# Four edits in one kernel: the decay product of k on GpSimd, older-state products on four quarters of the array, constants in pieces, and the exit of the routing rounds

## The chip, the cores and the metric

The kernel runs on one core of one Trainium2 chip. The time is the device time of one execution in microseconds (us), the median of the runs. A core has five engines that run side by side: TensorE (PE in the profile), VectorE (DVE), ScalarE (ACT), GpSimd (POOL) and SyncE (SP), whose queue issues most transfers.

## The reference

Three layers, one after the other, on 3072 tokens (4 sequences of 768) of 384 numbers (8 heads of 48):

```
f = sigmoid(f_logit)                      # attention, per sequence and head
for t: state = f[t][:, None] * state + outer(k[t], v[t]); y[t] = q[t] @ state
logits = y @ w_gate                       # 8 experts, 384 tokens each
# (token, expert) pairs by falling logit: a pair is taken if the token is free and the expert not full
out[tokens of e] = relu(y[tokens of e] @ w1[e]) @ w2[e]
h = out @ w_in;  result = (h * cos(h)) @ w_out
```

## The kernel before

**Attention.** The state is not stepped through time. A sequence is cut into 6 chunks (NC) of 128 times (C), so there are 24 chunks. Inside a chunk, q and k are stored turned, head dimension by time: 4 pairs of heads j (NP), the two heads a of a pair on partitions 0 to 47 and 64 to 111. For each chunk n:

- ScalarE makes f by a tanh and a scaled copy (lines 749 to 761).
- VectorE (`decays`, line 977) makes `after`, the product of all decays behind a time, by a scan that runs backwards and takes its start values from `seed` in PSUM; its reciprocal for the whole chunk; and `b`, the product up to a time over the total, by a second scan. Then (`scaled`, line 988) kt = k * after and qt = q * b.
- TensorE (`body`, line 1286) multiplies kt with qt to scores (line 1306), one product for each head, 48 rows deep; turns kt (line 1318); and multiplies turned kt with v to the update u (line 1331). VectorE masks the scores with `causal` into `at` (line 1021), one operation for each a.
- y of chunk n has two terms that are summed in PSUM: `inside` (line 1260), masked scores times v, and `earlier` (line 1275), the decayed older state `sdec` times qt: 8 products of 48 by 48 by 128, whose inputs and outputs lie on the same half of the partitions, so on two of the array's four quarters.
- GpSimd (lines 680 to 697) copies the chunk's total decay out of `after`, adds u to the older state and multiplies by the total (`sdec`).
- ScalarE copies y out of PSUM, TensorE turns it back and multiplies with the gate in one product (`turn_y`, line 1249), and ScalarE copies y and the logits' parts out.

Each engine does its part in program order. VectorE's order in step n is: `after`, reciprocal and `b` of chunk n+1, two masks of chunk n, kt and qt of chunk n+1. TensorE's order is: `inside` and `earlier` of chunk n-1, scores and turns of chunk n, `turn_y` of chunk n-1, update of chunk n. ScalarE's order in step n (line 799) is: copy of y of n-1, a piece of the first expert's weights rounded, turned k, y and logits of n-1, the update u, then tanh and f of chunk n+2, and the piece negated. `after` exists once, so the next scan waits for kt of the chunk before and for GpSimd's copy of the total (line 981). f exists once too and waits for the scan `b` before it (line 759).

GpSimd also makes the constants of the routing in blocks of many tiny operations, each waiting for the one before: `route_constants` after chunk 3, `levels` after chunk 5, `coarse_constants` after chunk 7, `next_constants` after chunk 9 (lines 698 to 705).

**Routing.** All choices are found by rounds. VectorE's `prepare` (line 1062) marks each token's best expert (`propose`, line 1054), spreads the values, counts proposals and writes `go_on`, two registers' worth of "another round". TensorE turns the values (`turn_v`, line 1351), VectorE and ScalarE count values above a threshold (lines 1115 and 868), TensorE sums the answers (`next_search`, line 1394), and `reject` (line 1134) strikes out tokens. The loop itself is in `rounds` (line 427): an engine reads one register of `go_on`, loops while it is positive, and then reads the other for a second kind of round. TensorE multiplies identities as fillers (`warm`, line 1347). There are three rounds of the first kind, none of the second. After the last round VectorE copies the choices by row, scans them, gets an offset from TensorE (line 1413), and makes each token's place; one-hots `ohl` (line 1194) times `ohh` on TensorE give the tokens' indices.

**Experts.** GpSimd gathers 3 tiles of tokens (line 725), TensorE turns them behind fillers (lines 1441 to 1455), and the experts' products follow (line 1433), three for each pair of operands. Nothing in this part changes.

## Time and profile before

| | us |
|---|---|
| median of 3 runs | 857.15 (854.55 to 861.82) |
| the profiled execution | 856.74 |
| its span, first to last instruction | 855.0 |
| attention, to the end of the logits | 152.0 |
| routing, to the end of the one-hot products | 73.45 |
| index, gather and first turns | 9.5 |
| experts | 620.05 |

Over the span TensorE is busy for 789.9 us (92%), VectorE for 488.2 (57%), ScalarE for 468.3 (55%) and GpSimd for 125.9 (15%). The mean granted clock of TensorE is 0.966 of full speed. The shares are means over stages with different limits, so each stage has to be read by itself. A timeline's durations overlap a little: the start of the next operation says how much of an engine's time one takes.

### The profile page before, as it was taken

The page shows a single profiled execution, that of the slowest core. Times are in us where ns is not written, and L with a number is a line of the kernel's source. Part 1 is how long each engine was busy: PE and PEld are TensorE (multiplying, and loading weights), DVE is VectorE, ACT ScalarE, POOL GpSimd, SP SyncE. Part 2 cuts the span into 40 slices and gives each one's busy share as a digit, 9 for nine tenths or more (in the row PEclk, how much of TensorE's full clock was granted, in tenths as well). Part 3 has the DMA queues.
Part 4 walks back from the last instruction along what each step waited for, and adds up shares of the span by engine and source line. Part 5 has one row for each costly group of instructions (what it writes and reads, how often), then busy time and mean ns, then how long its engine had stood idle before and what let it go on. Part 6 is the DMA issues. An engine that isn't in the chain of part 4 may idle for free.

```text
span 855.0 us, 15375 instructions
## 1 busy us (share of the span) xinstructions
PE 789.9 (92%) x5556; PEld 766.1 (90%) x5556; DVE 488.2 (57%) x952; ACT 468.3 (55%) x884; POOL 125.9 (15%) x201
## 2 busy tenths in 40 slices
PE   5887989578699999999999999999999999999995
PEld 4776877467599999999999999999999999999995
DVE  7997998777426633661564266255517634661662
ACT  4665776544617832862594277249417833852542
POOL 1564323000200120002011101200020120001001
PEclk9998999776799999999999999999999999999998
DMA  9986894960264524071443417143432714160000
GB/s 225 275 238 175 248 241 121 296 136 0 50 156 147 103 74 162 19 144 56 147 78 78 130 63 147 55 147 61 86 104 98 142 60 147 31 116 28 1 1 28
DMA packets 27800, 98.65 MB, mean 115 GB/s; under 512 B 4400, under 2 KB 7472, under 8 KB 25840
## 3 DMA queue, kind: packets, MB, share of 16 engines
q0 software_dynamic: 8480, 40.90, 22.7%
q1 hardware_dynamic: 19280, 57.24, 22.2%
q8 instruction: 23, 0.38, 0.2%
q14 instruction: 17, 0.14, 0.1%
HBM read 88.68 MB, written 9.44 MB: 115 GB/s over the span
## 4 chain that ended last, share of the span: by engine, by line
PE 76%; DVE 5%; issue 1%; ACT 1%; POOL 0%; DVEq 0%; ACTq 0%
PE ps L1435 23%; PE ps L1437 23%; PE ps L1436 23%; PE ps L1360 2%; PE ps L1430 1%; PE ps L1442 1%; ACT junk L868 1%; PE ps L1349 0%; DVE junk L1115 0%; DVE ohl L1194 0%; DVE junk L1094 0%; PE ps L1257 0%; DVE Vx L1068 0%; DVE qt L995 0%; DVE at L1021 0%
## 5 line engine op out<-in xcount | busy, mean ns | idle before, releaser
L1435 PE MATMUL ps<-m_hi,w_hi 128*128 128x384 f32 x384 | 130.8, 341 | 0.2 <-DVE m_lo L1219 0.2
L1437 PE MATMUL ps<-w_hi,h_lo 128*128 128x384 f32 x384 | 129.7, 338 | 0.0
L1436 PE MATMUL ps<-w_lo,h_hi 128*128 128x384 f32 x384 | 129.3, 337 | 0.0
L1436 PE MATMUL ps<-m_lo,w_hi 128*128 128x384 f32 x384 | 129.1, 336 | 0.0
L1437 PE MATMUL ps<-m_hi,w_lo 128*128 128x384 f32 x384 | 129.0, 336 | 0.0
L1435 PE MATMUL ps<-w_hi,h_hi 128*128 128x384 f32 x384 | 128.9, 336 | 0.0
L1206 DVE SCALAR_TENSOR_TENSOR h_lo<-ps,h_hi 128x384 fp32r<-128x384 f32 x64 | 35.7, 558 | 152.0 <-ACT h_hi L894 152.0
L894 ACT ACTIVATE h_hi<-ps 128x384 fp32r<-128x384 f32 x64 | 31.5, 492 | 145.6 <-PE ps L1437 145.6
L1226 DVE TENSOR_TENSOR h_lo<-turn,h_hi 128x384 fp32r<-128x384 f32 x128 | 71.0, 555 | 57.6 <-ACT h_hi L917 57.6
L927 ACT ACTIVATE turn<-ps,quarter 128x384 f32<-128x384 f32 x128 | 73.8, 577 | 46.2 <-PE ps L1437 46.1
L921 ACT ACTIVATE turn<-turn 128x384 f32<-128x384 f32 x128 | 67.6, 528 | 42.6 <-DVE turn L1236 42.6
L1230 DVE TENSOR_TENSOR turn<-ps,turn 128x384 f32<-128x384 f32 x128 | 71.1, 555 | 13.8 <-ACT turn L921 5.0
L1236 DVE TENSOR_TENSOR turn<-turn,whole 128x384 f32<-128x384 f32 x128 | 71.5, 559 | 4.4
L1435 PEld LDWEIGHTS ps<-m_hi,w_hi 128*128 128x128 f32 x384 | 72.1, 188 | 1.3 <-issue 0.5
L1234 DVE TENSOR_SCALAR whole<-turn 128x384 f32<-128x384 f32 x128 | 46.4, 362 | 46.6 <-ACT turn L927 46.6
L1435 PEld LDWEIGHTS ps<-w_hi,h_hi 128*128 128x128 f32 x384 | 72.1, 188 | 0.1
L1436 PEld LDWEIGHTS ps<-m_lo,w_hi 128*128 128x128 f32 x384 | 72.2, 188 | 0.0
L1436 PEld LDWEIGHTS ps<-w_lo,h_hi 128*128 128x128 f32 x384 | 72.1, 188 | 0.0
L1437 PEld LDWEIGHTS ps<-m_hi,w_lo 128*128 128x128 f32 x384 | 72.1, 188 | 0.0
L1437 PEld LDWEIGHTS ps<-w_hi,h_lo 128*128 128x128 f32 x384 | 72.0, 188 | 0.0
L917 ACT CAST h_hi<-turn 128x384 fp32r<-128x384 f32 x128 | 65.2, 509 | 10.2 <-DVE turn L1230 10.2
L1435 PE MATMUL ps<-x_hi,w_hi 128*128 128x384 f32 x192 | 64.4, 335 | 0.2 <-DVE x_lo L1202 0.2
(237 smaller groups left out, 1534.8 us busy)
## 6 DMA issues: line engine op xcount, KB each, us to landing
w_lo<-in_w_dram POOLq DMA_DIRECT2D x16, 1536.0 KB, 11.3
w_raw<-in_w_dram SPq DMA_DIRECT2D x14, 1536.0 KB, 6.9
zqk<-in_zqk_dram SPq DMA_DIRECT2D x42, 192.0 KB, 3.7
vin<-in_vpad_dram SPq DMA_DIRECT2D x24, 256.0 KB, 4.2
w_raw<-in_wfirst_dram SPq DMA_DIRECT2D x24, 256.0 KB, 4.6
w_lo<-in_wfirst_dram POOLq DMA_DIRECT2D x2, 3072.0 KB, 25.2
x_rows<-y SPq DMA_DIRECT2D x24, 192.0 KB, 4.0
zqk<-in_zqk_dram SPq DMA_DIRECT2D x42, 96.0 KB, 4.0
```

What stands on the lines that cost most here:

```text
L894: nc.scalar.activation(h_hi[:, m % G, :], hid[m % NB], ACT.Relu).then_inc(hi_done, 1)
L917: nc.scalar.copy(h_hi[:, m % G, :], turn[:, m % G, :]).then_inc(hi_done, 1)
L921: nc.scalar.activation(turn[:, m % G, :], turn[:, m % G, :], ACT.Sin, scale=TWO_PI_BELOW).then_inc(cos_set, 1)
L927: nc.scalar.activation(turn[:, m % G, :], hid[m % NB], ACT.Identity, bias=quarter[:, 0:1], scale=1.0 / TWO_PI).then_inc(turn_set, 1)
L1206: nc.vector.scalar_tensor_tensor(h_lo[:, m % G, :], hid[m % NB], 0.0, h_hi[:, m % G, :].bitcast(F32), ALU.max, ALU.subtract).then_inc(lo_d ...
L1226: nc.vector.tensor_tensor(h_lo[:, m % G, :], turn[:, m % G, :], h_hi[:, m % G, :].bitcast(F32), ALU.subtract).then_inc(lo_done, 1)
L1230: nc.vector.tensor_tensor(turn[:, m % G, :], hid[m % NB], turn[:, m % G, :], ALU.mult).then_inc(g_set, 1)
L1234: nc.vector.tensor_scalar(whole[:, s % 2, :], turn[:, m % G, :], ROUND, ROUND, ALU.add, ALU.subtract).then_inc(whole_set, 1)
L1236: nc.vector.tensor_tensor(turn[:, m % G, :], turn[:, m % G, :], whole[:, s % 2, :], ALU.subtract).then_inc(frac_set, 1)
L1435: nc.tensor.matmul(out, w[0], x[0], start=first, stop=False)
L1436: nc.tensor.matmul(out, w[0], x[1], start=False, stop=False)
L1437: return nc.tensor.matmul(out, w[1], x[0], start=False, stop=last)
```

## The change

- kt is made by GpSimd, after the copy of the total, and from chunk 2 on also after the scan `b` and behind a piece of constants; GpSimd's state update of the same step waits for qt. TensorE and the load of q and k wait for kt as well.
- In the odd pairs of heads the two heads change places in the layout of f_logit, q and k (a line on the host), while v and y keep theirs. So `earlier` uses all four quarters of the array; y of even and odd pairs lies in two PSUM banks. `seed` goes to one bank as bf16, and other PSUM tiles move.
- `route_constants` runs before the first chunk; `levels`, and the two other blocks cut into eight functions, run at chunks 0 to 7, ahead of kt.
- In the routing: one scan and one step replace three steps of `propose`; the copy by row goes to ScalarE, and the scan and the offset are made in every round; both registers are read at once; 7 fillers (14 records in the trace) stand ahead of the search's wait; the count is multiplied after 4 turns and not 8; one-hots are 24 operations and not 3; and the first fillers before the tokens go from 16 to 10, those between tiles from 4 to 2.

The diff, cut to its core:

```diff
@@ constants
-    LEAST = 1e-20
+    LEAST = 2.0 ** -66
-    OH_PARTS = 3
-    WARM = 16
-    WARM_TOKENS = 4
+    OH_PART = 6
+    WARM_WAIT = 7
+    WARM = 10
+    WARM_TOKENS = 2
@@ PSUM
-        py = ps[:, 6, :]
-        py_last = ps[:, 0, :]
+        py = ps[:, 1:3, 0:2 * C]
+        py_last = ps[:, 3:5, 0:2 * C]
+        seed_pairs = ps[:, 0, 0:NP * (C + 1) // 2]
+        seed = ps[:, 0, :].bitcast(BF16)[:, 0:NP * (C + 1)].rearrange("p (j t) -> p j t", t=C + 1)
...
+        def half(j, a):
+
+            return a ^ (j % 2)
@@ rounds
-                eng.reg_load(go, go_on[0:1, kind:kind + 1])
-                with eng.While(lambda: eng.snap(go) > 0):
+                with eng.While(lambda: eng.snap(go[kind]) > 0):
...
-                    eng.reg_load(go, go_on[0:1, kind:kind + 1])
+                    ask()
@@ SP
                     sp.wait_ge(qt_done, n - SLOTS + 1)
+                    sp.wait_ge(kt_done, n - SLOTS + 1)
                     load_qk(n, s, D)
@@ GpSimd
+            route_constants()
             for n in range(NT):
                 pool.wait_ge(after_done, n + 1)
...
                 nc.gpsimd.tensor_copy(total[:, n % NC], after[:, :, 0]).then_inc(total_kept, 1)
+                if n == 0:
+                    levels()
+                if n == 1:
+                    coarse_starts()
+                    coarse_steps()
+                if n > 1:
+                    pool.wait_ge(b_done, n + 1)
+                if n == 2:
+                    coarse_groups()
+                if n == 3:
+                    next_starts()
+                if n == 4:
+                    next_steps()
+                if n == 5:
+                    next_groups()
+                if n == 6:
+                    next_bits()
+                if n == 7:
+                    next_ends()
+                s = n % NC % SLOTS
+                pool.wait_ge(qk_loaded[s], n // NC * (32 * NC // SLOTS) + 32 * (n % NC // SLOTS + 1))
+                if n > 0:
+                    pool.wait_ge(a_done, 2 * n)
+                nc.gpsimd.tensor_tensor(kt[:, n % 2, :, :], zqk[:, s, 2], after[:, :, 1:C + 1], ALU.mult).then_inc(kt_done, 1)
                 if n % NC:
                     b, c = n // NC, n % NC - 1
                     pool.wait_ge(u_copied, b * (NC - 1) + c + 1)
+                    pool.wait_ge(qt_done, n + 1)
...
-                if n == 3:
-                    route_constants()
-                if n == 5:
-                    levels()
-                if n == 7:
-                    coarse_constants()
-                if n == 9:
-                    next_constants()
@@ ScalarE
             def expand(r):
+                act.wait_ge(ch_set, r)
+                nc.scalar.copy(ch_rows[:], by_row(ch)).then_inc(rows_set, 1)
                 act.wait_ge(v_set, r)
@@ VectorE
-                nc.vector.tensor_tensor(kt[:, c % 2, :, :], zqk[:, c % SLOTS, 2], after[:, :, 1:C + 1], ALU.mult).then_inc(kt_done, 1)
                 nc.vector.tensor_tensor(qt[:, c % 2, :, :], zqk[:, c % SLOTS, 1], b[:, :, 1:C + 1], ALU.mult).then_inc(qt_done, 1)
...
-                then(nc.vector.tensor_tensor(eq[:], eq[:], over_tokens(eweight[:]), ALU.mult))
-                then(nc.vector.tensor_reduce(best[:, 1, :], eq[:], AX.X, ALU.max))
-                then(nc.vector.tensor_tensor(ch[:], eq[:], over_experts(best[:, 1, :]), ALU.is_equal))
+                then(nc.vector.tensor_tensor_scan(flat(nth), flat(by_token), flat(eq), 0.0, ALU.mult, ALU.add))
+                nc.vector.scalar_tensor_tensor(ch[:], nth[:], 1.0, eq[:], ALU.is_equal, ALU.mult).then_inc(ch_set, 1)
...
+                dve.wait_ge(rows_set, r)
+                    nc.vector.tensor_tensor_scan(flat(pre), flat(reset), flat(ch_rows), 0.0, ALU.mult, ALU.add).then_inc(last_set, 1)
...
-            for part_no in range(OH_PARTS):
...
+            for i in range(NT):
+                nc.vector.tensor_scalar(ohl[:, i, :], lanes[:], lane[:, i:i + 1], None, ALU.is_equal).then_inc(ohl_set, 1)
@@ TensorE
-                            r = slice(DP * a, DP * a + D)
-                            i = nc.tensor.matmul(out[r, j * C:(j + 1) * C], sdec[r, c % 2, j, :], qt[r, c % 2, j, :],
+                            r = slice(DP * half(j, a), DP * half(j, a) + D)
+                            i = nc.tensor.matmul(out[DP * a:DP * a + D, j % 2, j // 2 * C:(j // 2 + 1) * C], sdec[r, c % 2, j, :], qt[r, c % 2, j, :],
                                                  start=False, stop=True, skip_group_check=True)
...
+                    pe.wait_ge(kt_done, n + 1)
                     pe.wait_ge(qt_done, n + 1)
...
                 m.then_inc(v_turned, 1)
+                pe.wait_ge(last_set, r)
+                nc.tensor.matmul(off_ps, onerow[:], ebase[0:1, :], start=True, stop=False)
+                nc.tensor.matmul(off_ps, tri[:], pre[:, :, NT - 1], start=False, stop=True).then_inc(last_offset_done, 1)
                 pe.wait_ge(go_on_set, r)
...
             def next_search(r, own):
+                warm(WARM_WAIT)
                 pe.wait_ge(bit_set[0], own * NEXT_PASSES - (NEXT_PASSES - 1))
@@ host
+    zqk[:, :, 1::2] = zqk[:, :, 1::2, ::-1]
```

## Rows read from the trace of the kernel before

**Rows 1.** windows by stage: from:to, length, then busy time (instructions) by engine, clock, DMA.

```profile
5.60:137.93 132.33, 112.51 (x1533) 97.26 (x1534) 119.39 (x163) 86.92 (x185) 49.96 (x121) 0.97 0.88 233
...
152.00:225.45 73.45, 46.87 (x292) 42.64 (x293) 54.03 (x145) 37.77 (x68) 1.30 (x1) 0.72 0.47 119
...
234.95:855.00 620.05, 609.69 (x3519) 607.45 (x3519) 303.59 (x623) 328.57 (x603) 62.34 (x59) 0.99 0.36 90
```

**Rows 2.** the timeline, one undisturbed chunk: start, length, engine, line, what, idle before.

```profile
88.77 1.22 DVE L982 TENSOR_TENSOR_SCAN after<-f,ps 128x516 f32<-128x516 f32 x1
...
92.70 1.09 PE L1271 MATMUL ps<-at,vin 128*64 128x128 f32 x16 [0.50 <-DVE at L1021]
...
93.72 1.08 PE L1282 MATMUL ps<-qt,sdec 48*48 48x128 f32 x16
...
94.17 1.22 DVE L982 TENSOR_TENSOR_SCAN after<-f,ps 128x516 f32<-128x516 f32 x1
...
95.64 1.23 DVE L986 TENSOR_TENSOR_SCAN b<-f,over 128x516 f32<-128x516 f32 x1
...
97.28 0.67 PE L1331 MATMUL ps<-vin,ks 128*64 128x48 f32 x16
...
98.56 1.09 DVE L995 TENSOR_TENSOR qt<-zqk,b 128x512 f32<-128x512 f32 x1
...
99.57 1.22 DVE L982 TENSOR_TENSOR_SCAN after<-f,ps 128x516 f32<-128x516 f32 x1
```

**Rows 3.** windows of GpSimd's three constant blocks: length, busy (instructions), clock, DMA.

```profile
38.90:44.80 5.90, 4.86 (x15) 1.00 1.01 270
...
49.90:55.70 5.80, 4.67 (x13) 1.00 0.79 213
...
61.90:70.60 8.70, 7.16 (x20) 1.00 0.91 217
```

**Rows 4.** the timeline: first score product, first scans of chunks 2, 8 and 23.

```profile
9.86 2.08 PE L1306 MATMUL ps<-qt,kt 48*128 48x128 f32 x16 [9.86 <-DVE qt L995]
...
16.41 1.23 DVE L982 TENSOR_TENSOR_SCAN after<-f,ps 128x516 f32<-128x516 f32 x1 [1.69 <-ACT f L761]
...
50.37 1.22 DVE L982 TENSOR_TENSOR_SCAN after<-f,ps 128x516 f32<-128x516 f32 x1
...
137.85 1.22 DVE L982 TENSOR_TENSOR_SCAN after<-f,ps 128x516 f32<-128x516 f32 x1
```

**Rows 5.** groups by line, and the products of state by duration (min/median/max).

```profile
L641 POOL TENSOR_TENSOR group_next<-spread,group 128x128 bf16<-128x128 f32 x1 | 0.4, 426 | 0.1
...
L697 POOL TENSOR_TENSOR sdec<-state,total x20: 506/837/1308, 15.6 to 142.9; 128x192 f32<-128x192 f32 x20
```

**Rows 6.** the timeline of TensorE: turning the values, and four fillers, at either clock.

```profile
185.61 1.97 PE L1360 MATMUL ps<-ident,Vx 128*128 128x128 f32 x8 [0.36 <-DVE Vx L1068]
...
187.45 2.43 PE L1360 MATMUL ps<-ident,Vx 128*128 128x128 f32 x16
...
192.18 2.05 PE L1349 MATMUL ps<-ident 128*128 128x128 f32 x8
...
206.00 1.14 PE L1349 MATMUL ps<-ident 128*128 128x128 f32 x8
...
212.49 1.09 PE L1360 MATMUL ps<-ident,Vx 128*128 128x128 f32 x8 [0.36 <-DVE Vx L1068]
...
213.45 1.94 PE L1360 MATMUL ps<-ident,Vx 128*128 128x128 f32 x16
```

**Rows 7.** the timeline of VectorE: last choice, the exit from the rounds, the one-hots.

```profile
211.22 0.36 DVE L1060 TENSOR_TENSOR ch<-eq,best 128x192 f32<-128x192 f32 x1
...
216.68 0.33 DVE L1174 COPY ch_rows<-ch 128x192 f32<-128x192 f32 x1 [2.23 <-issue]
...
217.04 0.56 DVE L1176 TENSOR_TENSOR_SCAN pre<-reset,ch_rows 128x192 bf16<-128x192 f32 x1
...
221.37 3.49 DVE L1194 TENSOR_TENSOR ohl<-lanes,lane 128x1024 bf16<-128x1024 bf16 x3
```

More of the change, by code:

```diff
@@ L188, in build @@
         Lr = sb("Lr", [P, NT, E], where=route)
-        best = sb("best", [P, 2, NT], where=route)
+        best = sb("best", [P, NT], where=route)
+        nth = sb("nth", [P, NT, E], where=route)
+        by_token = sb("by_token", [P, NT, E], where=route)
         eq = sb("eq", [P, NT, E], where=route)
@@ L213, in build @@
         pos = sb("pos", [P, NT], where=route)
[L214 removed]
+        lane = sb("lane", [P, NT], where=route)
         first_row = sb("first_row", [P, NT], where=route)
@@ L765, in yT_over @@
                 act.wait_ge(y_done, n + 1)
-                nc.scalar.copy(yT[:].rearrange("p a t -> p (a t)"), py_last if final else py).then_inc(yT_copied, 1)
+                nc.scalar.copy(yT[:].rearrange("p a i t -> p a (i t)"), py_last if final else py).then_inc(yT_copied, 1)
             def y_over(bi, c, n):
@@ L1072, in prepare @@
                 dve.wait_ge(counted, r)
-                then(nc.vector.tensor_scalar(excess[:], cnt_ps[0:1, :], float(CAP), 0.0, ALU.subtract, ALU.max))
-                then(nc.vector.tensor_reduce(left[:, 0:1], excess[:], AX.X, ALU.add))
+                then(nc.vector.tensor_scalar(excess[:], cnt_ps[0:1, :], float(CAP), -float(E * CAP), ALU.max, ALU.add, accum_out=left[:, 0:1]))
                 nc.vector.scalar_tensor_tensor(go_on[:, 0:1], left[:, 0:1], left[:, 1:2], left[:, 0:1], ALU.not_equal, ALU.mult)
                 nc.vector.tensor_copy(go_on[:, 1:2], left[:, 0:1]).then_inc(go_on_set, 1)
+                dve.wait_ge(rows_set, r)
+                with nc.allow_low_precision("counts up to 24 are exact in bfloat16"):
+                    nc.vector.tensor_tensor_scan(flat(pre), flat(reset), flat(ch_rows), 0.0, ALU.mult, ALU.add).then_inc(last_set, 1)
                 dve.wait_ge(go_on_set, r)
-                then(nc.vector.tensor_copy(left[:, 1:2], left[:, 0:1]))
             then(nc.vector.memset(left[:], 0.0))
+            dve.wait_ge(by_token_set, 2)
             prepare(1)
@@ L1169, in _ @@
             before = steps[0]
-            rounds(dve, (coarse, fine))
+            last_round = rounds(dve, (coarse, fine))
             step_sem[0] = vc
@@ L1173, in _ @@
             steps[0] = 0
-            then(nc.vector.tensor_copy(ch_rows[:], by_row(ch)))
-            with nc.allow_low_precision("counts up to 24 are exact in bfloat16"):
-                nc.vector.tensor_tensor_scan(flat(pre), flat(reset), flat(ch_rows), 0.0, ALU.mult, ALU.add).then_inc(last_set, 1)
-            dve.wait_ge(last_set, 1)
-            dve.wait_ge(last_offset_done, 1)
+            dve.wait_ge(last_offset_done, last_round)
             then(nc.vector.tensor_tensor(place[:], pre[:].rearrange("p e i -> p i e"), over_tokens(off_ps), ALU.add))
@@ L1270, in inside @@
                     for a in range(2):
-                        i = nc.tensor.matmul(out[DP * a:DP * (a + 1), j * C:(j + 1) * C], vin[:, c % SLOTS, 2 * j + a, :], at[:, a, j, :],
-                                             start=(j == 0), stop=(c == 0), skip_group_check=True)
+                        i = nc.tensor.matmul(out[DP * a:DP * (a + 1), j % 2, j // 2 * C:(j // 2 + 1) * C], vin[:, c % SLOTS, 2 * j + a, :], at[:, half(j, a), j, :],
+                                             start=(j < 2), stop=(c == 0), skip_group_check=True)
                 return i
```

82 lines of the change are left out of this document (49 added, 33 removed).

## The prediction

> **What bounds the kernel now.** I read the stages first, then the chain, then one undisturbed chunk and the routing rounds. The stages [rows 1] show three parts. From 234.95 us on the experts keep TensorE busy for 609.69 of 620.05 us at clock 0.99, on products that the diff leaves alone; only 235 us are open. Up to 137.93 us the attention has VectorE busy for 119.39 of 132.33 us and TensorE for 112.51. The routing, 152 to 225.45 us, is a serial chain through VectorE, ScalarE and TensorE, with TensorE at clock 0.72.
>
> In the attention two things bind together. VectorE's own work is one: from the scan at 94.17 to that at 99.57 [rows 2] it has no gap. The other is a loop over two chunks: the scan at 88.77 leads to the decay-weighted scores, which release the inner products at 92.70; these, the older-state products at 93.72, the score products, turns and state update follow in order on TensorE up to 97.28; then ScalarE copies the update and makes the next f, and the scan at 99.57 can start. That is 10.80 us for two chunks, 5.40 each, the same as VectorE's. Shortening only one of the two therefore gives little. Nine chunks from 88.77 to 137.85 [rows 2, 4] average 5.45 us, batch ends included; the fifteen from 50.37 average 5.83, since the constants that GpSimd makes in blocks of 5.9, 5.8 and 8.7 us [rows 3] hold up the copy of the totals, for which the next scan waits.
>
> **Part one: kt on GpSimd.** VectorE loses its kt (0.69 us), and qt falls from 1.09 beside a GpSimd product [rows 2] to about 0.69, as both GpSimd products of the state are now held until qt is made. VectorE's cycle is then 5.40 less 0.6 (kt's pitch, from its start to qt's, a little under its duration) less 0.4, so 4.4 us. The loop has no kt in it and keeps its length.
> How long is kt on GpSimd? No row has it. A product of 128 elements took 0.426 us, one of 192 at best 0.506 [rows 5]. The difference gives 1.25 ns an element at the least, and for 512 about 0.9 us; twice that slope, as a product with two whole inputs is likely to need, gives 1.3. By the slowest row, 1.308 us for 192, it is 3.5; by the median, 0.837, 2.2. I take 1.3, since the change lets kt start when the scan b has ended, 2.7 us after its own cycle's first scan [rows 2], beside the masks, which read PSUM, and the slow rows lie beside scans and qt. It ends 4.0 us into the cycle, hidden behind masks and qt. Queued behind it on GpSimd are only the state and its decay, 1.1 us, due a cycle later; SP's load of q and k gets a wait on kt, over two chunks ahead of need.
> The Trainium skill (SBUF — State Buffer, section "SBUF: two separate sides") says that GpSimd and a VectorE operation with two SBUF inputs exclude each other for the whole instruction. The qt of 1.09 us [rows 2] agrees. By it qt would begin when kt ends, 0.1 us later than without it, inside the slack of 0.9.
>
> **Part two: older-state products on four quarters.** The 8 products took 1.00 us, 93.72 to the next start, as 16 records [rows 2]. The update at 97.28 has as many records of 48 columns and took 0.67, 42 ns a record. That is my floor for issue and weight load, so they fall to 0.67: 0.33 from the loop of two chunks, 0.17 a chunk. Bounds: 0 (they don't overlap more) to 0.5 (they halve). The Trainium skill (TensorEngine Tiling (Array Packing), section "Performance Considerations") gives some 60 cycles of overhead to each product, which lets them halve; by that the loop would give 0.25 a chunk, 1 us more in all.
> So the cycle becomes 5.28 us (5.45 less 0.17), and not VectorE's 4.4: 0.9 us of what VectorE gains turns into waiting for f.
>
> **Part three: constants in pieces, first on GpSimd's queue.** The route constants now run before the first total, between 3 and 5.3 us, free, since the first scan ends at 6.8 (the first product at 9.86 [rows 4] less kt, qt, b and the reciprocal). Then levels (5.9 us in the trace) stand ahead of the first kt. GpSimd waited for scans in there; I take 15% off each block, 5.0. The first product moves from 9.86 to 6.9+0.2+5.0+1.3 = 13.4, 3.5 later, and through the update and f of chunk 2 the scan at 16.41 moves to 19.95. The piece at chunk 1 (8 of 13 instructions, 3.0 us) ends within that. At chunks 2, 3 and 4 the pieces (5 instructions, 1.9; 6 of 20, 2.3; 4, 1.5) stand between b and kt, and the next scan waits for kt: cycles of 2.75+piece+1.3, so 6.0, 6.35 and 5.6. Those of chunks 5 to 7 (0.8 to 1.0) fit in 5.28. The scan of chunk 8 starts at 53.7 against 50.37, 3.3 late. From there fifteen cycles of 5.28 take 79.2 us against 87.5 before: the scan of the last chunk starts 5.0 us early. Without the 15% it is 3.0; with pieces at half, 7.5.
> At the end qt is reached 0.5 earlier without kt, and one set of older products is 0.33 shorter on the path: 0.9 with the last chunk's.
> The seed of the scan in bf16, the new banks and the moved copies have the same sizes and count nothing; the scan may change by some ns, and a slower one would add to both loops.
>
> **Part four: routing.** Its searches stall TensorE, and its clock drops to 1.2 GHz: the turning of the values took 4.27 us at the low level (185.61 to 189.88) and 2.90 at the high one (212.49 to 215.39) [rows 6]; four fillers took 2.05 and 1.14. The change puts 7 fillers ahead of each wait for a search's first answer: 14 records, 2.0 us at the high level, 3.6 at the low, against a counting of 2.2. If they keep the clock up, each of three looping rounds gains 1.1 (1.37 in the worst), and one gains 1.2 more around its fillers. TensorE has now 0.5 us of offsets and 2.0 of fillers before it looks, 0.3 later than the answer: 0.8 lost in three. The choice swaps three steps of 0.39 (0.36 [rows 7] and its pitch) for a scan of 0.6 and one step: 0.2 in each of five. Rounds: 3.3+1.2+0.6-0.8 = 4.3, and 0.4 for the other two choices; the coarse search comes out even.
> Exit: today VectorE waits 2.23 us, then copies 0.37, scans 0.57 and gets the offset, 3.5 us from 214.45 to 217.95. With both registers read at once and scan and copy done earlier, the offset is there at 215.9 (the turning's end and 0.5): 1.9 gained. The scan inside each round is hidden behind the turning.
> One-hots: 3.49 us for three [rows 7] become 24 small ones. They were 0.145 us a tile; at twice that rate they take 1.75, at the 0.33 of the 192-column copy [rows 7] scaled to 128 columns 5.3. I take 0.11 a tile, 2.7 in all, nearer the first as the one-hots are dense bf16 rows now: 0.7 gained, bounds 1.7 gained and 1.8 lost. Half of the fillers between token tiles goes, 0.57 by [rows 6]; the first ten-filler burst ends before the tokens land. Total of this part: 4.3+0.4+1.9+0.7+0.6 = 7.9.
>
> **Sum.** 5.0+0.9+7.9 = 13.8 us off the profiled execution's 856.74 us (span 855.0, 1.7 around it), which is 0.4 under the median of 857.15: **843 us**.
>
> **Rivals.**
> *The fillers don't hold the clock.* For: the clock fell here after gaps of 2 us, and turning waits remain. Then 3.6 us of fillers stand in front of answers due in 2.2: 2.0 lost in each of three rounds and 3 in the coarse search, 9, and the 4.5 of clock isn't gained: 843+13.5 = 856 in full, 850 if half. Against: the gaps that are filled are the longest. Chance 0.15.
> *VectorE's relief counts in full.* If f is made earlier than the loop says, cycles go to TensorE's own, 5.25 (92.70 to 97.95 [rows 2]) less 0.33, 4.9: 15 times 0.38, 837. The loop's rows speak against it. Chance 0.12.
> *The quarters don't overlap.* No row shows products on the crossed quarters. The 0.33 a loop is lost, 0.17 in each of fifteen cycles and at the end: 846. Chance 0.13.
> *GpSimd's kt is late in every chunk (slower).* By the slowest row, 3.5 us, the next scan waits for kt and then qt: 2.75+3.5+0.6 = 6.85 a cycle, 1.57 over 5.28, fifteen times 24, and 2.2 in eight early ones 18: 843+42 = 885. It decides from 2.3 us on: there eight times 1.0 and fifteen times 0.4 take up the 13.8. For it: GpSimd's products met scans here [rows 5]. Against it: kt waits for b, and nothing else with two SBUF inputs runs on VectorE until qt. Chance of over 2.3, 0.06; of about 2.2, 854 us, 0.04.
> **How the numbers follow.** My case has 0.50 and its own range is 838 to 848 (the bounds of the pieces and the one-hots). Ahead of it lies the relief in full, behind it the quarters, the fillers and kt. Range 832 to 855: it leaves out the full loss of the clock and the late kt, 0.15, and some beyond the relief. One per cent, 8.6 us, is what a measurement tells from no change. Faster than 848.6: my case, the relief, the quarters and a quarter of the fillers' case, 0.78. Within 1%: 0.17. Slower: 0.05.
>
> **What would show it.** Scans after chunk 8 at 5.2 to 5.3 us with VectorE idle before them, released by f; kt on GpSimd at 1.3 us and ending before qt; older products at 0.67 us; the scan of chunk 8 near 54 us and of the last near 133; the clock over 0.9 between 165 and 210 us; the offset used within 2 us of the last decision. A kt over 2 us, scans released by kt after chunk 8, or a clock under 0.8 in the rounds would make it wrong.

## The result, and the profile after

The changed kernel took 851.83 us (median of 20 runs, 848.66 to 858.01), the kernel before 858.01 us (median of 20 runs beside it, 854.45 to 861.82). The ratio is 0.9929 with a 95% interval of 0.9909 to 0.9949: about 6.1 us gained, inside the range, but less than half of the 13.8 us forecast. The profiled execution of after took 853.86 us, its span is 852.1 against 855.0.

From the windows of the kernel after, by stage, answering to [rows 1]; then the passage from the attention's third sequence to its fourth, the three looping rounds, and the last turning. Below, a sequence is called a batch and the passage between two an edge; the third number from the end of a line is the granted clock as a share of full speed:

```profile
5.60:138.60 133.00, 109.23 (x1522) 94.03 (x1524) 102.29 (x140) 86.30 (x185) 65.70 (x128) 0.96 0.86 232
152.00:223.65 71.65, 52.61 (x374) 47.71 (x375) 54.25 (x167) 40.53 (x74) 1.30 (x1) 0.82 0.49 125
232.70:852.10 619.40, 609.07 (x3519) 606.76 (x3519) 303.23 (x623) 328.47 (x603) 62.26 (x59) 1.00 0.36 90
...
114.50:123.40 8.90, 8.90 (x98) 7.85 (x95) 4.57 (x7) 3.91 (x10) 2.22 (x4) 0.62 0.76 216
...
171.80:183.50 11.70, 8.96 (x74) 8.27 (x74) 9.29 (x26) 6.09 (x12) 0.00 (x0) 1.00 1.03 211
183.50:195.30 11.80, 10.38 (x74) 9.48 (x74) 9.45 (x27) 6.20 (x12) 0.00 (x0) 0.86 0.20 42
195.30:206.80 11.50, 9.11 (x74) 8.27 (x74) 9.31 (x26) 6.05 (x12) 0.00 (x0) 1.00 0.00 0
...
210.20:215.70 5.50, 5.46 (x28) 5.13 (x28) 1.94 (x8) 3.72 (x8) 0.00 (x0) 0.60 0.02 4
```

VectorE's work in the attention fell from 119.39 to 102.29 us, and the stage did not get shorter. GpSimd's rose from 49.96 to 65.70. The routing gained where its rounds are, at clock 1.00, 0.86 and 1.00; its last turning ran at 0.60.

The timeline of VectorE in the kernel after has these scans (start, length, idle before and what ended it), answering to [rows 4]:

```profile
20.15 1.23 DVE L1035 TENSOR_TENSOR_SCAN after<-f,ps 128x516 f32<-128x516 f32 x1 [2.07 <-ACT f L809]
27.63 1.23 DVE L1035 TENSOR_TENSOR_SCAN after<-f,ps 128x516 f32<-128x516 f32 x1 [2.99 <-ACT f L809]
56.61 1.23 DVE L1035 TENSOR_TENSOR_SCAN after<-f,ps 128x516 f32<-128x516 f32 x1 [1.13 <-ACT f L809]
...
138.51 1.23 DVE L1035 TENSOR_TENSOR_SCAN after<-f,ps 128x516 f32<-128x516 f32 x1
```

Set against the prediction's sum, profile against profile (us, minus is gained):

| stretch | forecast | measured | from |
|---|---|---|---|
| to the scan of chunk 8 | +3.3 | +6.2 | 56.61 against 50.37 |
| 15 cycles to the last scan | -8.3 | -5.6 | 81.90 against 87.48 |
| last scan to the logits' ends | -0.9 | -0.5 | 13.90 against 14.44 |
| to the first threshold applied | -0.4 | +2.2 | 19.38 against 17.19 |
| three rounds | -4.3 | -4.4 | 35.03 against 39.40 |
| last threshold to the place | -1.9 | -0.2 | 8.90 against 9.07 |
| place to the end | -1.3 | -0.6 | 636.4 against 637.05 |
| sum | -13.8 | -2.9 | 852.1 against 855.0 |

The twenty executions of the changed kernel fall into ten of 848.7 to 851.0 us, with a mean granted clock of 0.974 to 0.981, and ten of 852.7 to 858.0 us, with 0.963 to 0.973, and the profiled one is of the second ten. The first, second, fourth and sixth lines of the table hold stretches in which TensorE's products take up to twice their time; the experiments separate these from the rest.

### The profile page after: what moved, and what is told of

It is laid out like the page before. It is cut to its first block, busy times and chain, and to the rows that moved or that the text cites. A ratio compares the mean times of both kernels' runs of the same rounds, so it can differ in the third digit from the quotient of the medians.

```text
span 852.1 us, 15577 instructions
## 1 busy us (share of the span) xinstructions
PE 789.3 (93%) x5614; PEld 764.1 (90%) x5614; DVE 470.4 (55%) x949; ACT 469.9 (55%) x889; POOL 145.1 (17%) x224
## 4 chain that ended last, share of the span: by engine, by line
PE 79%; DVE 5%; issue 1%; ACT 1%; POOL 1%; DMA 0%; DVEq 0%; ACTq 0%; POOLq 0%
PE ps L1491 24%; PE ps L1493 24%; PE ps L1492 24%; PE ps L1414 2%; PE ps L1323 1%; PE ps L1359 1%; PE ps L1309 1%; PE ps L1486 1%; DVE junk L1172 1%; DVE junk L1151 1%; PE ps L1385 0%; PE ps L1372 0%; DVE ohl L1246 0%; PE ps L1403 0%; DMA xg<-x_rows,idx 0%
## 5 line engine op out<-in xcount | busy, mean ns | idle before, releaser
L1282 DVE TENSOR_TENSOR turn<-ps,turn 128x384 f32<-128x384 f32 x128 | 71.0, 555 | 13.8 <-ACT turn L971 5.0
```

Source lines behind the costliest of these rows:

```text
L1282: nc.vector.tensor_tensor(turn[:, m % G, :], hid[m % NB], turn[:, m % G, :], ALU.mult).then_inc(g_set, 1)
```

## The experiments

Chunks are counted from 0; "the scan of chunk 8" is the first scan of each chunk's decays, as above. The kernels were measured in four series of four, each beside the kernel before; each ratio is to the kernel before of its own series, and kernels of different series are compared by their ratios and by their profiles. "Cold" below means that TensorE's products take about twice their short time.

### Halves of the change, products at the edges, pieces behind

**Only the attention's edits** on the kernel before.

> Only the attention's edits on the kernel before (k times the decays on GpSimd, the four quarters, the constants in pieces, the new seeds and banks); routing as before. Theory A (the attention gave nothing: what the shorter cycle saved between scans 8 and 24 was spent at the start and at the boundaries of the batches): 0 us against before, within 1.5 us. Rival B (the attention did give the 5 to 6 us that the prediction gave it, and the routing edits lost them): -5 us, scan of the last chunk near 133 us.

856.3 us, ratio 0.9979 (0.9953 to 1.0004). Close to theory A: 1.8 us by the ratio, and the scan of the last chunk at 136.38, with one cold edge (scans 9.26 us apart). **Only the routing's edits**:

> Only the routing's edits on the kernel before. Theory A (rounds 4.4 us shorter, exit and one-hots not): -4 to -6 us against before, all of what the whole change gains. Rival B (the routing needs the attention's early end): 0 to -2 us. If the slow first turning of TensorE in the profile after (5.1 us for 24 tiles, 2.9 before) comes from the attention's edits, this kernel shows 2.9 again and the two parts alone add up to more than the whole.

854.78 us, ratio 0.9958 (0.9933 to 0.9983). Theory A holds in sign: by their ratios the attention's part gave 1.8 us (0.0 within its interval) and the routing's 3.6, together about the whole. The first turning of the values is slow in both parts alone (from the logits' ends to the first threshold 19.5 and 18.8 us, before 17.2), so it does not hang on either part. It is slow too in a kernel below whose routing is that of the kernel before (18.8 us): the 17.2 are those of one profile.

**Products at the edges.** In chunk 0 of a batch the trace of the kernel after shows TensorE idle, and slow behind it:

```
 if c == 0:
+    for i in range(7):
+        nc.tensor.matmul(ps[:, 1, 256:256 + P], ident[:], ident[:], start=True, stop=True)
     pe.wait_ge(v_loaded[...], ...)
 ... inside(n - 1, ...)
```

> The kernel after with seven products of the identity on TensorE ahead of the within-chunk products of each batch's last chunk, where it idles 2 us. Theory A (the clock falls because of that idle time, and the slow products make f late): the products stay at the short time (scores 1.1 us, not 2.1), the scan that came 7.5 and 8.9 us after the one before comes about 5.5 after it, scan of the last chunk 3 to 5 us earlier, -3 to -5 us against after. Rival B (f is late there for another reason, ScalarE or a transfer): 0, or up to +1 where the extra products hold up the real ones.

849.01 us (848.45 to 850.01), ratio 0.9901 (0.9880 to 0.9921), and the span of the profiled execution 846.7. Timeline of the kernel after around the last edge, TensorE, ScalarE's f and VectorE:

```profile
114.23 1.09 PE L1323 MATMUL ps<-at,vin 128*64 128x128 f32 x16 [1.96 <-DVE at L1073]
...
115.95 2.08 PE L1359 MATMUL ps<-qt,kt 48*128 48x128 f32 x16
...
118.86 1.87 PE L1309 MATMUL ps<-back,yT 128*128 128x104 f32 x8
...
120.67 1.10 PE L1385 MATMUL ps<-vin,ks 128*64 128x48 f32 x16
...
122.75 0.63 ACT L809 ACTIVATE f<-zqk 128x512 f32<-128x512 f32 x1
...
123.41 1.23 DVE L1035 TENSOR_TENSOR_SCAN after<-f,ps 128x516 f32<-128x516 f32 x1 [3.44 <-ACT f L809]
```

The same place with the seven products (x14 records at L1348):

```profile
109.32 1.75 PE L1348 MATMUL ps<-ident 128*128 128x128 f32 x14
...
111.30 1.09 PE L1324 MATMUL ps<-at,vin 128*64 128x128 f32 x16 [0.23 <-issue]
...
112.91 1.16 PE L1361 MATMUL ps<-qt,kt 48*128 48x128 f32 x16
...
114.49 1.04 PE L1310 MATMUL ps<-back,yT 128*128 128x104 f32 x8
...
117.78 1.23 DVE L1036 TENSOR_TENSOR_SCAN after<-f,ps 128x516 f32<-128x516 f32 x1 [1.51 <-ACT f L810]
```

After 1.96 us without work the scores took 2.08 us where they take 1.16 else, everything up to the update stretched alike, f came at 122.75, and VectorE waited 3.44 us for it. With TensorE kept busy the scan came 6.03 us behind the one before it, where it had been 8.88. The scan of the last chunk moved from 138.51 to 132.88, and its distance to the scan of chunk 8 from 81.90 to 77.47 us. Theory A holds for the profile; by the ratios the gain is 2.4 us, with intervals that overlap a little. That fits cold stretches that come in some executions only: the six runs of the edge kernel, 848.5 to 850.0 us, lie with the shorter ten of after, so the products take the long executions away and give the short ones next to nothing.

**The pieces behind the state product**, in place of ahead of k:

```
-if n == 0: levels()            # ... each chunk's piece, ahead of kt
 if n > 1: pool.wait_ge(b_done, n + 1)
-...
 ... kt ... state ... sdec ...
+if n == 0: levels()
+...
```

> The kernel after with each piece of the routing constants on GpSimd put behind the chunk's k and state products in place of ahead of them. Theory A (the pieces ahead of k cost the first eight chunks 6 us): scan of chunk 8 at 51 us and not 56.6, the end of the attention 5 us earlier, -5 us against after. Rival B (GpSimd is full in these chunks wherever the pieces stand): scan of chunk 8 at 55 to 57, 0 to -1 us.

849.39 us, ratio 0.9899 (0.9871 to 0.9926). The scan of chunk 8 came at 55.24, not at 51, as rival B had it. But this profile hides a gain: the scan of chunk 5 came at 34.75 where after has 39.79, and then the granted clock was 0.50 from 41 to 50 us, behind 2.91 us without work on TensorE, and two cycles took 6.52 and 8.62 us where after has 5.51 and 5.69. From the timeline of GpSimd in this kernel:

```profile
35.79 0.27 POOL L656 TENSOR_SCALAR step_at<-is_lev,step_at 128x1 f32<-128x1 f32 x1
36.16 1.28 POOL L657 TENSOR_SCALAR step_at<-is_lev,power 128x1 f32<-128x1 f32 x1
...
38.18 0.19 POOL L715 COPY total<-after 128x4 f32<-128x4 f32 x1
38.33 1.18 POOL L722 TENSOR_TENSOR kt<-zqk,after 128x512 f32<-128x512 f32 x1
```

A piece too long for the room behind the state runs into the next chunk's scans, where an instruction of one column, 0.26 us elsewhere, takes 1.28, and total and kt wait behind it all the same. So the side of kt matters in the first chunks, and behind kt the length of a piece against GpSimd's free time does; what the order would give without the cold stretch isn't shown.

### Thin pieces, the routing's entry, k back on VectorE

**Two instructions at a time**, on top of the edge kernel:

```
-the pieces by chunk
+pieces = (step for piece in (levels, coarse_starts, ..., next_ends) for step in piece())
 ... kt ...
+if n % NC == 0: take(4)
 ... sdec ...
+take(2)
```

> The kernel with products of the identity at the batches' edges, and the routing constants no longer in pieces of up to 5 us ahead of k, but two instructions (about 0.8 us) behind each chunk's state product, four in a batch's first chunk, until they are done in chunk 18. Theory A (in chunks 0 to 7 GpSimd is late with k by the length of the piece ahead of it, and the piece moved behind is as late where it is longer than the 1.1 us that GpSimd has free there): scan of chunk 8 at 48 to 50 us where it was 55.4, hi near 140.5, -6 us against the kernel with edges. Rival B (small instructions of GpSimd wait for VectorE's long scans, so that they cost wherever they stand): scan of chunk 8 near 51 but later cycles 0.3 us longer, -1 to -2 us.

842.65 us, ratio 0.9835 (0.9795 to 0.9875). The scan of chunk 8 came at 50.11 against 55.41; the 15 cycles behind it took 81.46 against 77.47, the size that rival B had. But 2.4 of these 4.0 us lie in one cycle (6.83 us against 4.45) at the low clock. So theory A holds for the start, and of rival B at most a part; its profiled execution also had the routing's exit at the high clock.

**More products at the routing's entry**, on the edge kernel: eight ahead of the turning of the logits' ends, ten ahead of the first turning.

```
+for i in range(8): nc.tensor.matmul(ps[:, 1, 256:256 + P], ident[:], ident[:], start=True, stop=True)
 pe.wait_ge(max_set, 1)
 ...
+warm(10)
 turn_v(1, False)
```

> The kernel with products of the identity at the batches' edges, and eight more of them ahead of the turning of the logits' ends, ten ahead of the first turning of V. Theory A (TensorE's clock is low in the first turning because of the 2 us and 1.3 us without work ahead of it): the 24 tiles take 2.9 us, not 5.1, the first count 2.2 us earlier, -2 us against the kernel with edges. Rival B (the clock falls there whatever runs): the added products run at twice the time and hold up the turning: 0 to +2 us.

848.11 us, ratio 0.9879 (0.9850 to 0.9908), not distinguishable from 0.9901. Windows of this kernel, the first turning and three rounds:

```profile
152.60:155.50 2.90, 2.90 (x26) 2.73 (x26) 1.86 (x9) 1.21 (x3) 0.00 (x0) 1.00 1.04 223
163.30:174.80 11.50, 9.07 (x74) 8.27 (x74) 9.30 (x26) 6.11 (x12) 0.00 (x0) 1.00 1.03 247
174.90:188.50 13.60, 11.80 (x74) 10.86 (x74) 9.41 (x27) 6.05 (x12) 0.00 (x0) 0.75 0.41 83
188.50:202.20 13.70, 11.79 (x74) 10.85 (x74) 9.50 (x27) 6.15 (x12) 0.00 (x0) 0.75 0.00 0
```

The turning took 2.9 us instead of 5.1 and the stretch from the logits' ends to the first threshold 16.5 instead of 19.3, as theory A said. But the clock fell in the next rounds, and 4.1 us went there.

**k times the decays back on VectorE**, on the edge kernel:

```
-nc.gpsimd.tensor_tensor(kt[:, n % 2, :, :], zqk[:, s, 2], after[...], ALU.mult)     (GpSimd)
+nc.vector.tensor_tensor(kt[:, c % 2, :, :], zqk[:, c % SLOTS, 2], after[...], ALU.mult)   (ahead of qt)
```

> The kernel with products of the identity at the batches' edges, k times the decays back on VectorE behind the second scan, GpSimd's pieces where they are. Theory A (k on GpSimd shortens each undisturbed chunk by 0.25 us, and pays for it with 5 us in the first eight, where k waits for the pieces): scan of chunk 8 at 50 to 51 us, the 15 chunks after it 81 and not 77.5 us, together -1.5 us against the kernel with edges. Rival B (the shorter cycle comes from the four quarters alone): the 15 chunks after it 77.5 to 78 us, -4 to -5 us. Rival C (VectorE binds in full): 15 chunks after it 84 us or more, +2 us.

843.33 us, ratio 0.9825 (0.9798 to 0.9853). The scan of chunk 8 at 50.22, and the 15 cycles behind it 78.07 us against 77.47. Rival B: kt on GpSimd shortened the chunk by 0.04 us and cost the start 5.2.

**The kernel before with products at the edges** (into the bank of the turned k, free there).

> The kernel before with seven products of the identity on TensorE ahead of the within-chunk products of each batch's last chunk, where it is idle too. Theory A (the kernel before has no cold stretch there of its own: the shorter cycle made the idle time that lets the clock fall): 0 us, at most -1. Rival B (it has them in part of its runs): -2 to -4 us, and the spread of its runs, 854 to 862 us, narrows to that of the kernel with edges (848.5 to 850).

862.17 us, ratio 1.0048 (1.0025 to 1.0071). Theory A, and a loss besides: the profile of the kernel before has no cold products at its edges, so there was nothing to mend. Its cycles at the three edges are 5.33, 5.17 and 6.04 us, with the products 5.17, 6.35 and 6.21, 1.2 us more together. More was lost elsewhere: a cycle behind the last edge took 7.18 us and not 5.57, at a granted clock of 0.57 from 128 to 132 us, where the kernel before had none.

### The step undone by itself, and what the others are worth

**k on VectorE, nothing else** changed from the kernel after.

> The kernel after with one step undone: k times the decays back on VectorE, ahead of q; no products at the edges. Theory A (k on GpSimd costs the start 5 us and gives the later chunks 0.03 us each; its uneven chunks of 4.45 and 6.0 us also made the idle time at the edges in which the clock falls): 843 to 845 us, no scan more than 5.7 us after the one before between chunks 8 and 23. Rival B (the edges go cold with k on VectorE too): 846 to 849 us, with scans 7.5 us apart.

841.32 us (840.25 to 846.46), ratio 0.9789 (0.9757 to 0.9821): 18.6 us less than the kernel before of its series, and by the two ratios (0.9789 against 0.9929) 1.4% less than the kernel after. Theory A, and 2 us under its range; 1.9 of the difference in the profiles is a last turning of the routing that ran fast here. Groups of VectorE in this kernel, 57 to 137 us (busy, mean ns, idle before):

```profile
L1069 DVE TENSOR_TENSOR at<-ps,causal 128x512 f32<-128x512 f32 x32 | 20.3, 674 | 1.2 <-PE ps L1355 1.2
L1034 DVE TENSOR_TENSOR_SCAN b<-f,over 128x516 f32<-128x516 f32 x15 | 18.5, 1234 | 0.5
L1030 DVE TENSOR_TENSOR_SCAN after<-f,ps 128x516 f32<-128x516 f32 x14 | 17.2, 1226 | 2.0 <-ACT f L804 1.8
L1043 DVE TENSOR_TENSOR qt<-zqk,b 128x512 f32<-128x512 f32 x15 | 10.2, 683 | 0.0
L1042 DVE TENSOR_TENSOR kt<-zqk,after 128x512 f32<-128x512 f32 x15 | 10.2, 680 | 0.0
```

and the one of the kernel after for the same window:

```profile
L1035 DVE TENSOR_TENSOR_SCAN after<-f,ps 128x516 f32<-128x516 f32 x15 | 18.4, 1226 | 13.1 <-ACT f L809 13.1
```

In the kernel after VectorE waited 13.1 us for f in front of 15 scans; with kt taken back it waits 2.0, and the cycles are 5.01 and 5.36 us in turn, 5.20 on average. The 0.68 us of kt fills time that was idle. The scan of chunk 8 is at 49.99, of the last at 127.99, and no scan behind chunk 8 is over 5.62 us behind the one before, without any added product.

**Older-state products on two quarters again**, on the edge kernel with k on VectorE:

```
-    return a ^ (j % 2)
+    return a
-zqk[:, :, 1::2] = zqk[:, :, 1::2, ::-1]
```

> The kernel with products at the edges and k on VectorE, with the older-state products back on two quarters of the array (the host's swap of the odd pairs taken out with it). Theory A (the four quarters are what shortened the chunk, 0.17 to 0.22 us each): the 15 chunks behind chunk 8 take 81.3 us and not 78.1, +4 to +5 us against the kernel with edges and k on VectorE. Rival B (the cycle came down for another reason: the new banks, seeds of 2 bytes, the scores that no longer wait): 78 to 79 us, 0 to +1.

845.06 us, ratio 0.9820 (0.9794 to 0.9846). The 15 cycles took 81.15 us, 5.41 each, against 78.07: theory A, 0.21 us a chunk for the four quarters. The ratios (0.9820 against 0.9825) do not show it; against the kernel with k on VectorE alone, of the same series, it is 3.7 us slower (0.9820 against 0.9789, intervals that overlap a little). So the size rests on the profiles.

**No products in the waits for an answer** (`WARM_WAIT = 0`), on the same.

> The kernel with products at the edges and k on VectorE, without the seven products of the identity that TensorE does in each wait for an answer of the routing's search. Theory A (they keep the clock at its high level, and that is worth 1.1 us a round and the choice's part of it): a round 12.9 to 13.5 us and not 11.6, +3 to +5 us. Rival B (the rounds are shorter for the shorter choice and the count inside the turning alone): 0 to +1 us, rounds at 11.6 to 12.

844.05 us, ratio 0.9815 (0.9785 to 0.9844). Rounds of 11.9, 12.7 and 11.6 us against 11.7, 11.6 and 11.6, the clock 0.79, 0.77 and 0.80 in them against 1.00, 0.85 and 1.00. The products are worth 1.3 us in the profile, little more than rival B had, and nothing by the ratios (0.9815 against 0.9825). They do raise the clock, and that is worth little in this chain.

**Entry and offset together**, on the same: the products of the entry as above, and the offset's two moved into the turning:

```
 if i == 0 and half == 0: ... counted
+if i == 1 and half == 0:
+    pe.wait_ge(last_set, r)
+    the two products of off_ps, last_offset_done
 ...
 m.then_inc(v_turned, 1)
-the same three lines
```

> The kernel with products at the edges and k on VectorE, with products of the identity ahead of the routing's first turning (eight and ten), and with the two products of the offset inside the turning, behind its first twelve tiles, and not behind all 24. Theory A: the first turning at the short time (-2.7 us) and the offset used 5.5 to 6 us behind the last decision's threshold where it was 8.9 (-2.4 to -3 us), each of the three rounds longer by 0 to 0.3 us: 838 to 839 us. Rival B (each round is longer by the wait for the prefix scan inside the turning, 0.6 us): 840 us. Rival C (the clock falls in the rounds, as it did in the kernel with the same products ahead of the first turning): 842 to 844 us.

843.43 us, ratio 0.9794 (0.9769 to 0.9820). Rival C: after a first round of 12.4 us, rounds of 14.2 and 13.9 us at clock 0.76 and 0.75; the exit 6.7 us.

### What was still open

**Thin pieces with k on VectorE**, without products at the edges.

> The kernel with k back on VectorE (and no products at the edges), with the routing constants on GpSimd two instructions behind each chunk's state product, four in a batch's first chunk. Theory A (the pieces hold up the state in chunks 1 to 7 even where k does not wait behind them): scan of chunk 8 at 48 to 48.5 us and not 50, the later chunks at 5.20 us as before, -1.5 to -2 us against the kernel with k on VectorE. Rival B (the start is set by TensorE's cold products and the first transfers, the pieces are hidden once k is off GpSimd): 0 us. Rival C (as with k on GpSimd, small instructions in chunks 8 to 18 cost 0.3 us each): scan of chunk 23 later than 128, +1 us or more.

844.16 us, ratio 0.9857 (0.9823 to 0.9891). The scan of chunk 8 at 49.22 (0.8 earlier), of the last at 128.61 (0.6 later). Once kt isn't behind them the pieces cost the start under 1 us. Later it loses as much: two cycles took 5.98 us and not 5.32, so rival C in part, and no gain in the median.

**The offset's products inside the turning**, nothing at the entry.

> The kernel with k on VectorE, with the offset's two products inside the turning, behind the first twelve tiles, and nothing added at the routing's entry. Theory A (the offset waits for 24 tiles turned at half the clock; the rounds stay as they are): three rounds of 11.6 to 11.8 us, offset used 6.2 to 6.7 us behind the last threshold, -0.5 to -2.4 us against the kernel with k on VectorE. Rival B (the stall inside the turning makes TensorE idle in every round, and its clock falls there: the 14 us rounds of the kernel with entry and offset changed come from this, not from the entry): rounds of 13.5 to 14.2 us, +2 to +4 us.

844.04 us, ratio 0.9844 (0.9814 to 0.9873). From the timeline of TensorE in a round:

```profile
167.55 1.07 PE L1410 MATMUL ps<-ident,Vx 128*128 128x128 f32 x8
168.96 0.38 PE L1416 MATMUL ps<-ebase,onerow 1*128 1x8 f32 x2 [0.34 <-DVE pre L1129]
169.28 0.18 PE L1417 MATMUL ps<-pre,tri 128*128 128x8 bf16 x1
169.32 1.51 PE L1410 MATMUL ps<-ident,Vx 128*128 128x128 f32 x12
```

Wait and products push the second half of the turning back: rounds of 12.45 us, 0.8 longer each, at clock 1.00, 1.00 and 0.86, and the exit 7.0. So neither theory: a price of 2.5 us over three rounds, at nearly the full clock. The rest of the 14 us rounds came with the products at the entry.

**Twelve products ahead of each turning** (`WARM_ROUND = 12`).

> The kernel with k on VectorE, with twelve products of the identity and not six ahead of each turning of the routing, so that TensorE is busy up to the turning. Theory A (the 1.7 us without work between those products and the turning let the clock fall in the first and the last turning): both turnings at the short time in the profile, -2 to -4 us. Rival B (the clock falls for what came earlier, and twelve slow products reach into the turning): +1 to +4 us.

843.95 us, ratio 0.9841 (0.9812 to 0.9869). Both turnings were fast (17.6 us from the logits' ends to the first threshold against 18.8; exit 6.8), and two of the rounds took 12.75 us at clock 0.87. Gain and loss cancel, as in the kernel with more products at the entry.

**One-hots in three parts again.**

> The kernel with k on VectorE, with the one-hots of the places made in three parts of eight tiles again. Theory A (tile by tile gave nothing: 24 instructions at 0.165 us each against three of 1.2): from the place to the first product of the experts the same 20 us, 0 us. Rival B (the step of the prediction, TensorE starts earlier): +0.7 us.

842.2 us, ratio 0.9822 (0.9793 to 0.9850). From the place to the end 636.05 us against 636.4: theory A, the tile-by-tile one-hots gave nothing. Of the profiled executions, this one had the shortest span, 837.4 us; the kernel with k on VectorE alone, 841.32, has the lowest median, and the two are not told apart.

## Why the prediction was right and where it was not

By the ratio 6.1 of the 13.8 us came, and 2.9 in the profiled execution. Four steps failed, and hold 9.9 of the 10.9 us missing there: the start (3.3 us lost forecast, 6.2 measured), the fifteen cycles (8.3 gained forecast, 5.6 measured: no term for a low clock at the edges), the first turning of the routing (0.4 gained forecast, 2.2 lost), and the exit (1.9 forecast, 0.2 measured).

**Part one, kt on GpSimd: its time was right and its price too low.** kt took 1.18 us (1.3 forecast) and qt 0.71, the scans were released by f, and the loop over two chunks bound, all as forecast. What failed is the term for the first chunks, sized at 3.3 us: with kt moved it measured 6.2, and with kt taken back -0.4 (49.99 against 50.37). The prediction's own numbers spoke against the edit: VectorE's cycle less only the 0.4 us of qt is 5.0 us, already under the loop's 5.28, so taking kt away too could gain nothing in the later cycles, and cost 3.3 us at the start for 0.5 at the end. The runs say 5.2 to 6.6 us at the start, for 0.04 us a chunk, and with kt on VectorE every second cycle takes 5.01. The rival of a relief in full fell with it. qt's shorter time comes from holding the state products until qt is made, and stays when kt goes back.

On the rule of the Trainium skill (SBUF — State Buffer, section "SBUF: two separate sides"), that GpSimd and a VectorE operation with two SBUF inputs exclude each other: the trace agrees. The one-column instruction above took 0.27 us alone and 1.28 beside the scan b.

**Part three, the pieces.** The scan of chunk 2 was forecast at 19.95 and came at 20.15; the cycles of chunks 2, 3 and 4 at 6.0, 6.35 and 5.6, and were 7.48 (6.27 in the edge kernel: 1.2 of it lay behind cold score products, 2.08 us), 6.24 and 5.92. Of the 2.9 us missed up to chunk 8, 1.5 are in that first cycle. The step that failed besides is "those of chunks 5 to 7 fit in 5.28": they took 5.51, 5.69 and 5.62, 1.0 us more together. There a piece of 0.8 to 1.0 us stands ahead of kt, and kt took 1.51 and 1.59 us at two of them. In the kernel after (timeline of GpSimd) the piece, and the kt behind it, which then meets qt:

```profile
53.81 0.62 POOL L670 TENSOR_SCALAR starts_of<-group,is_lev 128x128 f32<-128x128 bf16 x1 [1.34 <-DVE b L1039]
54.52 0.22 POOL L671 TENSOR_SCALAR theta<-is_lev 128x1 f32<-128x1 f32 x1
...
54.93 1.59 POOL L739 TENSOR_TENSOR kt<-zqk,after 128x512 f32<-128x512 f32 x1
```

**Part two, four quarters: right.** From the timeline of TensorE in the kernel with k on VectorE, the older-state products and the next ones:

```profile
107.05 0.65 PE L1330 MATMUL ps<-qt,sdec 48*48 48x128 f32 x16
107.64 1.16 PE L1355 MATMUL ps<-qt,kt 48*128 48x128 f32 x16
```

0.65 us for the products (0.67 forecast, 1.08 in [rows 2]), and 0.59 from start to start where [rows 2] have 1.00, 0.21 us a chunk (0.17 forecast). By the overhead to each product that the Trainium skill states (TensorEngine Tiling (Array Packing), section "Performance Considerations"), an estimate lets them halve to 0.5; they didn't.

**The cycle, and a term that the sum lacked.** Without cold stretches it was 5.16 us against 5.28, 1.7 us better over fifteen. From 87.48 us the fifteen went to 81.15 with the constants out of these chunks, qt shorter and no cold stretch (the kernel before has one, clock 0.57 from 72 to 80 us, and these three are not separated); to 78.07 with the four quarters; and to 77.47 with kt on GpSimd. The profiled execution gave 4.4 us back at two edges, where with the uneven cycle (4.45 and 6.0 us in turn) TensorE is 1.54 and 1.96 us without work and the granted clock then falls from 2.4 to 1.2 GHz. The prediction weighed that fall in the routing alone. In the three profiled kernels with kt on GpSimd and no added products, cold stretches stand at the later edges (after, the attention's edits alone, the pieces behind: scans 7.5 to 9.3 us apart); in the five with kt on VectorE and none there, not one, though two of these had one in the first batch's edge (8.3 and 9.1 us). That the shorter cycle opened the gap is shown in part only: the kernel before has gaps of 1.69, 0.31 and 1.34 us at its edges and stays fast behind them, with kt on VectorE they are 1.11 to 1.80 us, and at the last edge 1.96 us was cold three times of three. The length alone does not decide: 1.54 us was cold in after and not in the attention's edits alone, 1.80 us cold in one kernel and not in another.

**Part four.** The rounds gained 4.4 us for 4.3 forecast, and that agreement is luck. The forecast counted from the one profile of the kernel before; the kernel with the attention's edits alone has the same routing and took 36.55 us for the three rounds, not 39.40, and the kernel before with products at the edges 36.50. Windows of the three rounds, the kernel before and the attention's edits alone:

```profile
169.50:182.00 12.50, 9.03 (x57) 8.25 (x57) 9.36 (x25) 5.66 (x10) 0.00 (x0) 0.77 1.03 234
182.00:196.00 14.00, 11.06 (x57) 10.35 (x57) 9.38 (x25) 5.66 (x10) 0.00 (x0) 0.62 0.22 44
196.00:208.90 12.90, 9.40 (x57) 8.60 (x57) 9.38 (x26) 5.68 (x11) 0.00 (x0) 0.76 0.00 0
```

```profile
169.70:181.80 12.10, 8.54 (x57) 7.80 (x57) 9.40 (x26) 5.68 (x11) 0.00 (x0) 0.78 1.02 206
181.80:194.50 12.70, 9.28 (x57) 8.48 (x57) 9.34 (x25) 5.64 (x10) 0.00 (x0) 0.77 0.15 32
194.50:206.30 11.80, 8.74 (x57) 7.99 (x57) 9.38 (x26) 5.67 (x11) 0.00 (x0) 0.79 0.00 0
```

Against these the edits gave 1.5 us in after and 1.7 in the routing's edits alone: the waits' products 1.3 and not 3.7, the shorter choice and the count inside the turning 0.3 (36.55 against the 36.20 of the kernel without the products). The rival that they don't hold the clock did not come. The exit failed at "the turning's end and 0.5": it is what happened, but the turning took 5 us at the low clock, where 2.9 was assumed. Timeline of the kernel after, and of the one with k on VectorE, whose last turning ran fast:

```profile
210.21 1.11 PE L1414 MATMUL ps<-ident,Vx 128*128 128x128 f32 x4 [0.89 <-DVE Vx L1123]
...
211.19 4.05 PE L1414 MATMUL ps<-ident,Vx 128*128 128x128 f32 x20
...
215.72 0.48 DVE L1233 TENSOR_TENSOR place<-pre,ps 128x192 f32<-128x192 bf16 x1 [3.41 <-PE ps L1421]
```

```profile
199.08 0.89 PE L1410 MATMUL ps<-ident,Vx 128*128 128x128 f32 x4 [0.43 <-DVE Vx L1119]
...
199.84 2.38 PE L1410 MATMUL ps<-ident,Vx 128*128 128x128 f32 x20
...
202.68 0.48 DVE L1229 TENSOR_TENSOR place<-pre,ps 128x192 f32<-128x192 bf16 x1 [1.73 <-PE ps L1417]
```

There the exit is 7.0 us against 9.07 before, the 1.9 us that were forecast and 0.2 more. The first turning failed alike: 5.1 us where the kernel before had 2.9 in its profile; with the routing unchanged it was slow in both other profiles. The one-hots were taken at 0.11 us a tile and took 0.165, inside the bounds, and gave nothing.

**What stays open.** Why the clock falls in later rounds when products are added ahead of the turnings (three profiled kernels of three, 12.75 to 14.2 us a round), and why the first turning is slow in nearly every profile without them. Open too is what decides, besides the length of a gap, whether an edge goes cold. In the routing added products don't simply hold the clock: what they gained at the turnings was gone in the rounds each time.

## What to carry to other kernels

Before moving an operation to an idle engine, ask what the loop that binds would gain: if nothing, the move can only cost, and it costs most where the new engine has other work queued. Test each step of a bundle by undoing it alone: one undone step was worth more than the whole change. A cold stretch behind an idle gap of TensorE can cost more than a shorter cycle saved; look for products at twice their length behind it. And before crediting an edit with a gain, look at the same unchanged code in other profiles: here it moved by 2.9 us by itself.

## What the runs showed of the hardware

- With TensorE idle for 1.96 us between products, the scores behind it took 2.08 us instead of 1.16, and the granted clock was 0.50 (1.2 GHz) from 116 to 122 us and 0.62 over the window of 8.90 us; with products of the identity in the gap, 1.16.
- Gaps of the same length, 1.54 and 1.80 us, were followed by slow products in one kernel and by fast ones in another.
- Filling the gaps of the kernel before, behind which its products were fast, cost 0.5% (ratio 1.0048), and a stretch at clock 0.57 came up in another place (128 to 132 us).
- A one-column instruction of GpSimd: 0.27 us alone, 1.28 beside VectorE's scan with two SBUF inputs. A product of 128x512 on GpSimd took 1.18 us, and 1.59 where qt had started 0.13 us before it; where kt had started 0.04 us before qt, qt took 1.69 us. On VectorE the same product takes 0.68.
